# P V in plain fp32 for all head pairs, and the third block's normalisation placed in the second block's down phase

## The diff under test

All pairs take the plain path: ScalarE copies P^T once to an fp32 tile, `PV0` and `PV1` multiply it with V as loaded, both heads of a pair in one step, and VectorE copies the result to `x_t`. The split V, the split P^T, `o_tmp` and the steps `V`, `R2` and `RV2` go. The third block's sums of squares, reciprocals and scalings become `R`, `RV` and `XN` steps at the head of the list that is dealt out over the second block's last down phase; the `XW` pieces follow them. The costs that the weaving uses for `PV0` and `PV1` are set anew.

```diff
@@ attention_order
             if turns and i2 == 1:
                 yield "PV1", p2, 0, 0
-                if p2 >= PLAIN:
-                    yield "PV1", p2, 1, 0
             if n >= LAG + TILES and i2 == FULL:
                 yield "PV0", p2 - 1, 0, 0
-                if turns and p2 >= PLAIN:
-                    yield "V", p2, 0, 0
@@ att_cost
-        return {"Q": 436, "PV0": 916, "PV1": 860, "R2": 700}.get(kind, 10)
+        return {"Q": 436, "PV0": 780, "PV1": 2150}.get(kind, 10)
@@ prep_order
         xw = [[("XW", t, n, 0)] for n in range(8)]
+        xn = [("XN", t, h, c) for h, c in HALF_ROWS]
+        norm = [[("R", t, 0, 0), ("R", t, 1, 0)], [("RV", t, 0, 0)], [("RV", t, 1, 0)], xn[:4], xn[4:]]
         if t == STAGE1:
             weights = [[(x, t * MLPS, n, 0)] for x, n in (("WA", 0), ("WS", 0), ("WB", 0), ("WA", 1), ("WS", 1))]
-            return [[], xw[0], xw[1] + weights[0], xw[2] + weights[1], xw[3], xw[4] + weights[2], xw[5], xw[6], xw[7]] + weights[3:]
-        xn = [("XN", t, h, c) for h, c in HALF_ROWS]
-        return [[("R", t, 0, 0), ("R", t, 1, 0)], [("RV", t, 0, 0)], [("RV", t, 1, 0)], xn[:4], xn[4:]] + xw
+            return norm + [xw[0], xw[1] + weights[0], xw[2] + weights[1], xw[3], xw[4] + weights[2], xw[5], xw[6], xw[7]] + weights[3:]
+        return norm + xw
@@ the weaving of the second block
-        if t + 1 == STAGE1:
-
-            at = now.index(("SQ", 3 * BATCH_PAIRS - 1, 0, 0)) + 1
-            norm = [("RV2", STAGE1, h, 1) for h in range(2)] + [("XN", STAGE1, h, c) for h, c in HALF_ROWS]
-            at += 3 * NORM_APART
-            now[at:at] = [("R2", STAGE1, h, 0) for h in range(2)]
-            for x in norm:
-                at += NORM_APART
-                now.insert(at, x)
@@ VectorE
-                elif kind == "T":
-                    n = ring_use[kind, a, b, c]
-                    src, hi, lo = t_views(b, c, ring_bank[n], (pt_hi, pt_lo))
-                    dve.wait_ge(ring_hi, ring_hi_no[n])
-                    nc.vector.tensor_tensor(lo, src, hi.bitcast(FP32), ALU.subtract).then_inc(ring_done, 1)
-                elif kind in ("PV0", "PV1"):
...
-                        x = nc.vector.tensor_tensor(dst, psum[0:D, ring_bank[n], col:col + toks], o_tmp[:, col:col + toks],
-                                                    ALU.add)
@@ ScalarE
-                elif kind == "T" and a < PLAIN:
+                if kind == "T":
                     n = ring_use[kind, a, b, c]
-                    src, dst = t_views(b, c, ring_bank[n], (pt_f,))
+                    src, dst = t_views(b, c, ring_bank[n])
                     act.wait_ge(ring_ready, n + 1)
                     nc.scalar.activation(dst, src, ACT.Copy).then_inc(pt_copied, 1)
@@ TensorE
-                elif kind == "PV1" and a < PLAIN:
+                elif kind == "PV1":
                     ring_taken(pe, ring_use["T", a, 2, 1])
-                    pe.wait_ge(v_f_loaded[a % 2], (a // 2 + 1) * 64)
+                    pe.wait_ge(v_loaded[a % 2], (a // 2 + 1) * 64)
                     apart(pe)
                     for kb in range(TILES):
                         c0 = max(kb * P - Q0, 0)
...
                             mm = nc.tensor.matmul(psum[hh * D:hh * D + D, bank, c0:Q1], v_f[a % 2][:, hh, kb, :],
                                                   pt_f[:, hh, kb * Q1 + c0:(kb + 1) * Q1], start=kb == 0, stop=kb == TILES - 1)
```

More of the change, by code:

```diff
@@ L240, in weave @@
         return got
-    RING = ("T", "Q", "PV0", "PV1", "R2")
-    NORM_APART = 9
+    RING = ("T", "Q", "PV0", "PV1")
     att = list(attention_order())
@@ L280, in attention_moe_program @@
     ring_use, ring_bank, ring_before, ring_held = {}, [], [], {}
-    o_before, o_last = {}, None
     for x in order:
@@ L290, in attention_moe_program @@
             ring_held[bank] = n
[L291 to L295, removed]
+    ring_by = ["ACT" if x[0] == "T" else "both" if x[0] == "Q" and x[1] >= PLAIN else "DVE" for x in ring_use]
     ring_hi_no = [sum(x == "both" for x in ring_by[:n + 1]) for n in range(len(ring_by))]
@@ L317, in attention_moe_program @@
             rms0.append(nr)
-            nr += halves(ph) if t != STAGE1 else 0
+            nr += halves(ph)
         y0.append(ny)
@@ L426, in attention_moe_program @@
             k_raw = sb(one, "k_raw", [P, TILES, 2, D])
-            v_raw = sb(one, "v_raw", [P, 2, TILES, D])
-            v_sp = sb(one, "v_sp", [P, 2, TILES, 2, D], F32R)
+            v_f = [sb(one, f"v_f{i}", [P, 2, TILES, D]) for i in range(2)]
+            pt_f = sb(one, "pt_f", [P, 2, PT_LEN])
             k_t = [sb(one, f"k_t{i}", [P, 2, S], F32R) for i in range(2)]
@@ L438, in attention_moe_program @@
             rden = [rden_all[:, i, :] for i in range(SLOTS)]
-            pt_hi = sb(one, "pt_hi", [P, 2, PT_LEN], F32R)
-            pt_lo = sb(one, "pt_lo", [P, 2, PT_LEN], F32R)
             mask_t = sb(one, "mask_t", [P, TAIL])
-            o_tmp = sb(one, "o_tmp", [D, 2 * Q0])
             gv_sp = [sb(one, f"gv_sp{i}", [P, 2, 2, KT, P], F32R) for i in range(GV_RING)]
@@ L445, in attention_moe_program @@
             with plain:
-                pt_f = sb(plain, "pt_f", [P, 2, PT_LEN])
                 k_f = [sb(plain, f"k_f{i}", [P, S]) for i in range(2)]
@@ L449, in attention_moe_program @@
                 q_tail_f = [sb(plain, f"q_tail_f{i}", [P, P]) for i in range(2)]
-                v_f = [sb(plain, f"v_f{i}", [P, 2, TILES, D]) for i in range(2)]
             xs1 = sb(one, "xs1", [P, 2, KT, W], F32R)
@@ L502, in attention_moe_program @@
         qk_loaded = sem("qk_loaded")
-        v_loaded = sem("v_loaded")
+        v_loaded = [sem(f"v_loaded{i}") for i in range(2)]
         zeroed = sem("zeroed")
-        v_hi = sem("v_hi")
-        v_lo = sem("v_lo")
         s_ready = sem("s_ready")
@@ L517, in attention_moe_program @@
         pt_copied = sem("pt_copied")
-        v_f_loaded = [sem(f"v_f_loaded{i}") for i in range(2)]
         sq_made = sem("sq_made")
@@ L523, in attention_moe_program @@
         rinv_done = sem("rinv_done")
-        rinv2_done = sem("rinv2_done")
         xn_done = sem("xn_done")
@@ L596, in t_blocks, with t_views @@
             return (1, 0) if i == 1 else range(i + 1)
-        def t_views(i, x, bank, places):
+        def t_views(i, x, bank):
             if i < FULL:
                 src = psum[:, bank, 0:width(i)]
-                if i:
-                    src = src.rearrange("p (k c) -> p k c", c=P)
-                return [src] + [pt_tile(pt, x, i) for pt in places]
+                return src.rearrange("p (k c) -> p k c", c=P) if i else src, pt_tile(pt_f, x, i)
             k0, k1 = T_TAIL[x]
             src = psum[:, bank, 0:(k1 - k0) * P].rearrange("p (k h c) -> p k h c", h=2, c=TAIL)
-            return [src] + [pt_tails(pt, k0, k1) for pt in places]
+            return src, pt_tails(pt_f, k0, k1)
         def plain_copies(p, u, bank):
@@ L629, in qkt_copies @@
             return got
[L631 to L638, removed]
         def batch_col(b):
@@ L736, in first_use @@
                 eng.wait_ge(u_done, q0[ph])
+                eng.wait_ge(rms_done, rms0[phases[ph][0]] + 2)
             elif winograd(before) and bank in (rms_bank(phases[ph][0], 0), rms_bank(phases[ph][0], 1)):
@@ L806, in load_v @@
             def load_v(p):
-                dst, loaded = (v_f[p % 2], v_f_loaded[p % 2]) if p < PLAIN else (v_raw, v_loaded)
+                dst, loaded = v_f[p % 2], v_loaded[p % 2]
                 for hh in range(2):
@@ L848, in _ @@
             sp.dma_start(s_in, sf).then_inc(s_loaded, 16)
-            sp.wait_ge(zeroed, 3)
+            sp.wait_ge(zeroed, 2)
             for p in range(2):
@@ L869, in _ @@
                     next_raw("gv", 0)
-                elif kind == "PV0" and a + 2 < PLAIN:
+                elif kind == "PV0" and a + 2 < PAIRS:
                     sp.wait_ge(ring_ready, ring_use[kind, a, b, c] + 1)
                     load_v(a + 2)
[L873 to L877, removed]
                 elif kind == "S" and b == FULL - 1:
@@ L954, in _ @@
                                                     pattern=[[-1, P]], channel_multiplier=1).then_inc(mask_done, 1)
[L955 to L959, removed]
                 elif kind == "N":
@@ L1030, in _ @@
             nc.vector.memset(zeros, 0.0).then_inc(relu_done, 1)
-            for x in v_f + [v_raw]:
+            for x in v_f:
                 nc.vector.memset(x[D:P, :, FULL, :], 0.0).then_inc(zeroed, 1)
@@ L1088, in _ @@
                     x.then_inc(ring_done, 1)
-                elif kind == "T" and a < PLAIN:
-                    pass
-                elif kind in ("PV0", "PV1") and a < PLAIN:
+                elif kind in ("PV0", "PV1"):
                     n = ring_use[kind, a, b, c]
+                    bb, tile = divmod(a, BATCH_PAIRS)
                     tok, toks = (0, Q0) if kind == "PV0" else (Q0, Q1)
@@ L1095, in _ @@
                     apart(dve)
```

(71 more changed lines are left out.)

## What the kernel has to compute

```python
scores = scale * np.matmul(q, k.transpose(0, 1, 3, 2))
cum = np.cumsum(np.maximum(s, 0.0), axis=-1)
bias = -(cum[:, :, :, None] - cum[:, :, None, :])
scores = np.where(causal, -1000000000.0, scores + np.minimum(bias, 0.0))
attn = np.exp(scores - np.max(scores, axis=-1, keepdims=True))
attn = attn / (np.sum(attn, axis=-1, keepdims=True) + 1e-09)
x = np.matmul(attn, v)                      # heads side by side: 2304 x 512
xn = x / np.sqrt(np.mean(x * x, axis=-1, keepdims=True) + 1e-06) * rms_g
x = (silu(xn @ w_gate) * (xn @ w_val)) @ w_out
return (silu(x @ w2_gate) * (x @ w2_val)) @ w2_out
```

## Where the time went without the edit

| what | value |
|---|---|
| time, median of 3 runs | 1144.75 us (1143.79 to 1146.18) |
| time of the profiled execution | 1150.06 us |
| its span | 1148.3 us |
| PE, TensorE matmul, busy | 1080.1 us, 94% |
| DVE, VectorE, busy | 781.6 us, 68% |
| ACT, ScalarE, busy | 636.8 us, 55% |
| POOL, GpSimd, busy | 728.6 us, 63% |
| mean granted TensorE clock | 0.978 of full speed |

### Profiler output for the unedited kernel

The page is one execution under the profiler, slowest core; times in us unless marked ns, Lnnn a source line. Parts: engine busy times, 40 slices in busy tenths (PEclk is TensorE's granted clock), DMA queues, the critical chain, the costliest instruction groups (busy, mean ns, idle before and its releaser), DMA issues.

```text
span 1148.3 us, 19446 instructions
## 1 busy us (share of the span) xinstructions
PE 1080.1 (94%) x6140; PEld 983.2 (86%) x6140; DVE 781.6 (68%) x1472; ACT 636.8 (55%) x1360; POOL 728.6 (63%) x770
## 2 busy tenths in 40 slices
PE   5877999999899899899789999999999999999998
PEld 3556999998699788788579999999879999999986
DVE  5667557647666776687849863788796876388742
ACT  3665555556466565755545553565645564365632
POOL 3564767667566676576758876387763877448731
PEclk9997999999999999999889999999999999999999
DMA  6642554344454443431322223022331223202211
GB/s 148 171 129 75 138 141 141 105 130 134 128 136 125 127 128 102 122 85 56 107 68 74 74 74 111 17 67 72 91 97 65 75 74 93 74 24 70 74 54 55
DMA packets 184069, 109.96 MB, mean 96 GB/s; under 512 B 64864, under 2 KB 163168, under 8 KB 183968
## 3 DMA queue, kind: packets, MB, share of 16 engines
q1 hardware_dynamic: 181536, 108.12, 33.2%
q10 hardware_dynamic: 2432, 0.59, 0.2%
HBM read 103.88 MB, written 4.79 MB: 95 GB/s over the span
## 4 chain that ended last, share of the span: by engine, by line
PE 44%; DVE 5%; issue 2%; ACT 1%; POOL 1%; DMA 0%; ACTq 0%; DVEq 0%; SPq 0%; POOLq 0%
PE psum L1746 29%; PE psum L1559 15%; DVE u_sp L1054 1%; DVE x_t L1203 1%; DVE b_sp L1062 1%; DVE x_t L1077 0%; DVE a_sp L1250 0%; DVE sq_sum L1150 0%; DMA out<-u_gate_val 0%; ACT u_sp L1341 0%; POOL s L1008 0%; ACT wo_sp L1330 0%; PE psum L1667 0%; DVE u_gate_val L1279 0%; PE psum L1706 0%
## 5 line engine op out<-in xcount | busy, mean ns | idle before, releaser
L1746 PE MATMUL psum<-b_sp,a_sp 128*128 128x384 f32 x2016 | 353.3, 335 | 2.4 <-ACT p L1491 1.2
L1746 PEld LDWEIGHTS psum<-b_sp,a_sp 128*128 128x128 f32 x2016 | 348.8, 188 | 6.4 <-issue 3.8
L1706 PE MATMUL psum<-xs,gv_sp 128*128 128x384 f32 x1152 | 238.0, 348 | 0.4 <-POOL gv_sp L927 0.4
L1706 PEld LDWEIGHTS psum<-xs,gv_sp 128*128 128x128 f32 x1152 | 194.6, 189 | 8.6 <-issue 4.3
L934 POOL TENSOR_TENSOR wo_sp<-raw,wo_sp 128x512 fp32r<-128x512 f32 x96 | 135.1, 1411 | 104.1 <-ACT wo_sp L1330 104.1
L1054 DVE TENSOR_TENSOR u_sp<-u_raw,u_sp 128x384 fp32r<-128x384 f32 (+1 forms) x96 | 128.1, 1336 | 83.5 <-ACT u_sp L1341 82.7
L1559 PE MATMUL psum<-wo_sp,u_sp 128*128 128x512 f32 x648 | 161.8, 408 | 16.6 <-DVE u_sp L1054 7.9
L1559 PEld LDWEIGHTS psum<-wo_sp,u_sp 128*128 128x128 f32 x648 | 124.6, 194 | 51.1 <-DVE u_sp L1054 11.6
L927 POOL TENSOR_TENSOR gv_sp<-raw,gv_sp 128x1024 fp32r<-128x1024 f32 x48 | 116.1, 2418 | 76.8 <-ACT gv_sp L1323 75.7
L1559 PE MATMUL psum<-u_sp,wo_sp 128*128 128x384 f32 x864 | 162.0, 342 | 0.8 <-DVE u_raw L1180 0.7
L1559 PEld LDWEIGHTS psum<-u_sp,wo_sp 128*128 128x128 f32 x864 | 150.8, 188 | 3.5 <-issue 1.4
(11 more groups left out here) (132 smaller groups left out, 1647.0 us busy)
## 6 DMA issues: line engine op xcount, KB each, us to landing
raw<-in_moe_w_gate SPq DMA_DIRECT2D x96, 256.0 KB, 3.0
raw<-in_moe_w_val SPq DMA_DIRECT2D x96, 256.0 KB, 3.4
raw<-in_moe_w_out SPq DMA_DIRECT2D x96, 256.0 KB, 3.0
cum_bc<-cum_scratch SPq DMA_DIRECT2D x32, 288.0 KB, 4.5
cum_tail<-cum_scratch SPq DMA_DIRECT2D x32, 144.0 KB, 3.8
q_raw<-in_q SPq DMA_DIRECT2D x30, 128.0 KB, 2.5
k_raw<-in_k SPq DMA_DIRECT2D x30, 128.0 KB, 2.5
v_raw<-in_v SPq DMA_DIRECT2D x24, 128.0 KB, 2.4
```

What stands on the lines that cost most here:

```text
L1706: mm = nc.tensor.matmul(psum[:, bank, 0:W], w_sp[:, w, int(g), kt, :], x_sp[:, x, kt, c * W:(c + 1) * W], start=kt == 0 and (w, x) == PASS ...
L1746: mm = nc.tensor.matmul(psum[:, bank, 0:W], a_sp[n % GV_RING][:, w, A_PLACE[a_name], kt, :], b_sp[:, x, B_PLACE[b_name], kt, :], start=fre ...
```

## A guess before measuring

TensorE was taken to bound the woven stages, waiting for VectorE and GpSimd in the second block's down phase; 1144.75 - 4 (matmuls) - 8 (waits) + 7 (normalisation) = 1139.75, said as 1139.5 us, range 1131 to 1149.

## Measured

New time over old: 0.9844, so faster.

The kernel after took 1127.18 us (median of 4 runs, 1125.94 to 1128.15) against 1144.88 us for the kernel before (median of 4 runs): a ratio of 0.9844, with a 95% interval of 0.9827 to 0.9861.

The account below looks back on a forecast made before the run.

Parts of the forecast that it names:

- the loss at 7 us: Second block's down phase: two reciprocals and eight scalings come in where VectorE is already busy; estimated 7 us lost.
- four of the eight pieces: Third block's input pieces slide behind the last remainder of u, under matmuls, so not all 13.3 us shows.
- the wait between the two sums of squares: Second block's down phase: TensorE waits once because both sums share a bank; within the 7 us loss.
- VectorE's added work: Second block's down phase: 13.3 us, from two reciprocals of 2.54 us and eight scalings of about 1.03 us.
- The shorter P V matmuls: Woven attention: plain fp32 saves TensorE 0.3 us for each of 12 pairs, some 4 us with the first part.
- the term for the waits: Woven attention: two thirds of the 7.3 us idle for P^T remainders, plus a lighter VectorE: some 8 us gained.
- The strongest way to the other side: All 13.3 us in line in the down phase, 2 us for the shared bank, only 4 us gained: 1156 us.

## Afterwards

### Why the gain was 17.7 us and not 5

**The main cause.** The gain comes from P V in plain fp32, above all from the remainders of P^T that VectorE no longer makes. With plain P V alone, and the normalisation left in the weave, the kernel took 1120.87 us, 24.9 us less than before (1145.75 us in the same series). With VectorE's remainders put back into that kernel, to a tile that nothing reads, it took 1135.59 us: 14.7 of the 24.9 us return. That run gave VectorE the work again and let a bank of PSUM come free, and P V start, only behind it; which share of the 14.7 us is VectorE's fuller queue and which the longer way to a free bank, no run separates. The other part of the change worked against it: with the normalisation moved as well the time is 1127.18 us, 6.3 us more.

**Where the prediction was right, and where by luck.** It said that the woven stages gain and the second block's down phase loses, and put the loss at 7 us, an estimate that it did not add up from rows. Beside plain P V the move cost 6.3 us, and the down phase grew from 48.8 to 56.0 us (against the kernel before by only 2.5 us, since plain P V had shortened it from 53.6). It said that four of the eight pieces that build the third block's inputs would slide behind the last remainder of u, under the last down matmuls and the third block's first products. They slid: one piece stood behind it before, five do after. In the second block's last down phase and the start of the third, TensorE's timeline in the kernel after reads:

```profile
546.10 6.48 PE L1461 MATMUL psum<-wo_sp,u_sp 128*128 128x512 f32 x18 [7.27 <-DVE u_sp L1009]
552.42 1.21 PE L1623 MATMUL psum<-b_sp,a_sp 128*128 128x384 f32 x6
554.73 1.31 PE L1623 MATMUL psum<-b_sp,a_sp 128*128 128x384 f32 x6 [1.10 <-POOL a_sp L976]
559.64 6.56 PE L1623 MATMUL psum<-b_sp,a_sp 128*128 128x384 f32 x24 [3.60 <-issue]
```

The last remainder of u comes 7.27 us late, because it stands in VectorE's queue behind the normalisation and the first pieces. Then the third block's products start, and stop twice: 1.10 us for a weight block from GpSimd, and 3.60 us for which the profile names no releaser, while VectorE makes the other pieces and two weight blocks. TensorE's waits in the phase with the move, and without it:

```profile
PE psum L1461 <- DVE u_sp L1009: 9.9, 5, 7.3
...
PE psum L1566 <- issue: 0.7, 1, 0.7
```

```profile
PE psum L1487 <- POOL wo_sp L904: 7.0, 3, 4.1
PE psum L1487 <- DVE u_sp L1019: 2.2, 1, 2.2
```

So the size of the loss came out for other reasons than the one given. Without the move TensorE waits here 7.0 us for GpSimd's split of w_out; with it this wait is gone, and the wait for u has grown by 7.7 us in its place. The loss shows where the pieces were meant to hide, in the 4.7 us of stops at the third block's first products; 0.7 us more are the wait between the two sums of squares, which the prediction had seen. VectorE's added work was 10.5 us and not 13.3: the two reciprocals took 2.54 us each, as forecast, but the eight scalings took 5.4 us and not 8.2:

```profile
L1133 DVE SCALAR_TENSOR_TENSOR x_t<-x_t,g_col,sq_sum 128x384 f32<-128x384 f32 x8 | 5.4, 737 | 0.0
```

And the prediction counted nothing for what the move gives back in the weave. That its 7 us came out is therefore luck in part. The shorter P V matmuls were sized right: the second part takes 2.21 us a pair instead of 2.50, the first 0.80 instead of 0.87, so 12 pairs give about 4.3 us; 4 had been said.

**The step that failed** is the term for the waits, "some 8 us in all". Of these, 4.9 us were two thirds of the 7.3 us that the transposes idled for the remainders (a third was left because ScalarE must still copy), and some 3 us were for all else that a lighter VectorE gives. The first part was right: the transposes' waits for P^T fell from 7.3 us to the 1.9 us for ScalarE's copies, by 5.4. The second was far too small: beside the shorter matmuls P V gave about 20.6 us (24.9 - 4.3), so some 15 us came where 3 had been counted. The prediction took the waits under the remainders' name for most of their price. But the 120 remainders, 0.48 us each on average, stand in one queue with all else that VectorE does, and in the kernel before VectorE also stood still for 46.1 us of the whole span in front of them, until ScalarE had made the rounded part:

```profile
L1108 DVE TENSOR_TENSOR pt_lo<-psum,pt_hi 128x384 fp32r<-128x384 f32 (+3 forms) x120 | 57.8, 483 | 46.2 <-ACT pt_hi L1386 46.1
```

The row maxima, the halves of Q and K and the reciprocals stand behind them in that queue, and the remainders behind those: in the kernel with the remainders put back one started 2.8 us after ScalarE's copy had ended (469.55 against 466.78 us), last behind a reciprocal of the normalisation, and TensorE's transposes waited 1.16 us for it. With the remainders put back into the kernel with plain P V alone, TensorE idled 7.6 us more in the second block's stage, of which 3.6 us had the remainder as releaser, 2.2 the row maximum or K, and 1.8 GpSimd's probabilities or w_out.

**What the prediction did not see** is that the two parts act on each other. The remainders cost most where the normalisation is woven, and the normalisation is best left in the weave once they are gone (medians of three series, in which the kernel before took 1144.88, 1145.75 and 1144.0 us):

| | normalisation woven | normalisation in the down phase |
|---|---|---|
| P V split | 1145.75 us | 1141.21 us |
| P V plain, remainders still made | 1135.59 us | 1131.6 us |
| P V plain | 1120.87 us | 1127.18 us |

The remainders cost 14.7 us beside the woven normalisation and 4.4 us beside the moved one. Moving the normalisation gains 4.5 us with split P V (11.0 us in the weave, of which the down phase took 5.8 back), 4.0 us with plain P V and the remainders still made (there the single runs of the two kernels overlap), and loses 6.3 us with plain P V, where in the traces the weave has only 3.8 us left to give and the down phase takes 7.2. It fits that plain P V had freed VectorE in the weave, from 163 of 228 us busy to 121 of 213, so that there was room for the normalisation where it stood.

**The rivals.** That the gain came from taking the normalisation out of the weave falls with its 4.5 us alone and its sign beside plain P V. That it came from TensorE's shorter matmuls falls with 4.3 us of 24.9. The way of the head outputs over ScalarE and VectorE, put back alone, gave 1123.95 us in runs that spread from 1119.9 to 1128.34: at most a small part. The strongest way to the other side that the prediction named, 1156 us with all 13.3 us of normalisation in line, did not come: moving the normalisation lengthened the down phase by 7.2 us, not by 15, and the transposes waited 1.9 us for ScalarE and not 7.3.

**What stays open.** 24.9 less 14.7 and 4.3 leaves about 6 us that no run isolated: the split of V, P V in two steps instead of one, the head outputs, and the new costs in the weaving, which shift the order of the steps. Most of it seems to lie in the down phase, which took 53.6 us before and 48.8 us with plain P V, with the remainders put back or not; the head outputs put back alone left it at 47.3 us.

### What to carry to other kernels

A wait that the profile puts down to one producer on an engine that works in order is the wait for its whole queue. What a change takes off that queue can be worth more than the waits under its own name: here 14.7 us, where the transposes had waited 7.3 us under that name. The busy share of the engine does not give the price either: with the remainders made, VectorE was busy for 70% of the second block's stage beside the woven normalisation and for 68% beside the moved one, and TensorE idled 9.8 us and 2.4 us. Look also for the time that the engine itself stands before such an instruction, waiting for a third engine (46.1 us here), and put the work back alone to price it. Two changes that load or unload the same engine in the same stage have to be tried in all four combinations: here one of them was worth 24.9 us, the other cost 6.3, and the same other would have gained 4.5 on the kernel before. After a change that frees an engine, ask again whether the work that was moved away from it for lack of room still has to go.

### What the runs showed of the hardware

A wait of TensorE can cost more than its length, by its clock, and not in every execution. In the two traces of the same kernel before, the same wait of 2.1 us for a remainder stands at 374 us. TensorE's timeline and a window (its columns as in the other windows, the granted clock third from the end) in the first trace:

```profile
376.09 0.41 PE L1628 MATMUL psum<-ident,probs 128*128 128x128 f32 x2 [2.12 <-DVE pt_lo L1108]
...
377.14 1.92 PE L1706 MATMUL psum<-xs,gv_sp 128*128 128x384 f32 x6
378.86 1.27 PE L1667 MATMUL psum<-pt_hi,v_sp 128*128 128x320 f32 x5
```

```profile
378.00:380.00 2.00, 2.00 (x10) 2.00 (x8) 0.56 (x4) 0.32 (x2) 2.00 (x2) 0.50 0.00 0
```

and the same in the second trace:

```profile
376.02 0.41 PE L1628 MATMUL psum<-ident,probs 128*128 128x128 f32 x2 [2.13 <-DVE pt_lo L1108]
...
377.07 1.32 PE L1706 MATMUL psum<-xs,gv_sp 128*128 128x384 f32 x6
378.23 0.75 PE L1667 MATMUL psum<-pt_hi,v_sp 128*128 128x320 f32 x5
```

```profile
378.00:380.00 2.00, 2.00 (x16) 2.00 (x15) 0.49 (x3) 0.51 (x3) 2.00 (x2) 1.00 0.00 0
```

In the first the granted clock fell to 0.50, 1.2 GHz, behind the wait, and five matmuls of P V took 1.27 us instead of 0.75; in the second it stayed at 2.4 GHz. From the start of the six gate and value matmuls to the start of the P V matmuls went 1.72 us in the one (377.14 to 378.86) and 1.16 us in the other (377.07 to 378.23). The first trace has a second such fall, at 443 us behind a wait of 1.46 us, and its whole stage is 2.6 us longer. The Trainium skill, page "TensorE: Matmul & The Clock Gate", section "Part 1: The HAM clock gate", says that the array's clock is throttled by default and released by recent activity; the fall behind a wait agrees with it, and the two traces show that the same wait may or may not bring it.

Plain fp32 was not dearer for TensorE than the split form. In the split form one pass over a head's 1216 columns of the second part takes 0.625 us (two passes from 146.07 to 147.32 us in the trace of before, 1.25 us); the plain form takes 2.21 us for both heads, 3.5 such passes, with the two heads' outputs on different halves of the 128 partitions. The Trainium skill, page "FP8 and Floating Point Precision", section "TensorE Precision Notes", says that true fp32 takes four passes; by that figure two heads one after the other would take eight, an estimate. The Trainium skill, page "TensorEngine Tiling (Array Packing)", section "Key Properties", says that different tiles of the array can run matmuls in parallel. The trace agrees with both together: 3.5 passes are near four and far from eight, and the records of the plain form start in pairs 6 ns apart (311.074 and 311.080 us, then 311.394 and 311.400), as two heads side by side would.
